# Group 0's merges in two parts and group 1 inverted whole, in a delta-rule layer with two expert layers

### What is the reference?

```python
for t in range(S):                       # B, H = 4, 8; S = 768; D = 48
    y[:, :, t] = q_t @ state
    state = state + beta_t * outer(k_t, v_t - state^T k_t)     # k normalised
x = y as (3072, 384)
h = x @ w_in;  g = where(h >= 1, h, where(h <= -1, 0, (h + 1)**2 / 4));  x = g @ w_out
h = x @ w_in2; g = h * clip(h + 3, 0, 6) / 6;                            out = g @ w_out2
```

### What does the change do?

Group 0's merges (`merge_1`, `merge_2`, `merge_t`) and its coupling take a part k: parts 0 and 1 are the first and second 16 blocks of group 0, which belong to couples 0, 1 and 2, 3. Part 1's work is placed behind and between the first two couples. Group 1 is no longer merged (MERGED = 1): VectorE runs `whole_step` for it. `merge_t` multiplies two of the four partition quarters. The first sum of squares of group 1 is taken on VectorE ahead of the first merge. The last two Gram products of group 2 move from between the couples to behind the first two hidden products; loads, emptying of banks and shares of the inversion move along.

```diff
-MERGED = 2
+MERGED = 1
...
+        PART = [(0, 0, NU // 2), (0, NU // 2, NU), (1, 0, NU)]
+        def merge_bank(k):
+            return (hbank[0], ybank[1], Q)[k]
+        def turn_bank(k):
+            return (ybank[2], ybank[0], Q)[k]
...
 # DMA queue (chain_sync)
             load_norm(2)
-            load_gram(2 * GB + 2)
             load_chain(2)
             load_chain(3)
+            load_gram(2 * GB + 2)
             load_gram(2 * GB + 3)
+            load_chain(4)
+            load_chain(5)
             load_gram(2 * GB + 4)
             load_gram(2 * GB + 5)
-            load_chain(4)
-            load_chain(5)
             units_to(LEAD)
...
 # TensorE (chain_tensor)
-            merge_1(0, hbank[0])
-            merge_2(0, hbank[0])
-            e.wait_ge(gram_sb, 2 * GB)
-            merge_t(0, ybank[2])
-            first_cross_a()
+            merge_1(0)
+            merge_2(0)
+            first_cross_a(0)
+            merge_t(0)
+            e.wait_ge(mt_raw, GQ)
+            first_cross_b(0)
+            merge_1(1)
+            update_product(0)
+            update_product(1)
+            merge_2(1)
+            output_and_state(0)
+            output_and_state(1)
+            merge_t(1)
+            first_cross_a(1)
+            state_product(2)
+            state_product(3)
+            first_cross_b(1)
+            transpose_y(0)
+            transpose_y(1)
+            gram_to(2 * GB, ybank[0])
+            update_product(2)
+            update_product(3)
+            take(ybank[1])
+            keep_busy(4, ybank[1])
+            output_and_state(2)
+            output_and_state(3)
+            gram_to(2 * GB + 1, ybank[0])
             keep_busy(8, ybank[1])
-            e.wait_ge(mt_raw, GQ)
-            first_cross_b()
+            transpose_y(2)
+            transpose_y(3)
             keep_busy(8, ybank[1])
-            for q in range(0, GQ, 2):
...
+            for i in range(2):
+                units_to(1 + i)
+                gram_to(2 * GB + 2 + i, state_banks[i])
             e.wait_ge(gram_sb, 3 * GB)
-            for i, merge in enumerate((merge_1, merge_2, merge_t)):
-                units_to(MERGE1[i])
-                merge(1, Q)
             units_to(LEAD - 2)
...
 # ScalarE (chain_scalar)
+            merged_x(0)
+            first_cross_a(0)
+            merged_t(0)
+            merged_first(0)
             norm(1)
+            first_cross_b(0)
+            update_out(0)
+            update_out(1)
+            merged_x(1)
+            output(0)
+            output(1)
+            merged_t(1)
+            first_cross_a(1)
+            merged_first(1)
+            first_cross_b(1)
+            transposed(0)
+            transposed(1)
+            gram_out(2 * GB, ybank[0])
+            split_w(0)
...
+            split_w(1)
+            units_to(2)
+            gram_out(2 * GB + 2, state_banks[0])
+            gram_out(2 * GB + 3, state_banks[1])
             units_to(3)
             norm(2)
-            units_to(MERGE1[1])
-            merged_x(1)
-            units_to(MERGE1[2])
-            merged_t(1)
             units_to(LEAD - 2)
...
 # VectorE (chain_vector)
-                    a, b = GQ * g - (5.4 if g == 2 else 4.6), GQ * g - 0.9
+                    a, b = GQ * g - 4.6, GQ * g - 0.9
...
-                                if inv_at[0] == 1:
-                                    fill_share(1, 0.90 + 0.10 * (at[0] + more), 20)
-                                else:
-                                    fill_at(phase_of(at[0]) + more / 5)
+                                fill_share(1, 0.50 + 0.50 * (at[0] + more) / (LEAD - 2), 20)
...
+            norm_half(1, 0)
             merge_1(0)
-            fill_share(1, 0.01)
-            norm_half(1, 0)
             norm_half(1, 1)
             norm_root(1)
+            fill_share(1, 0.01)
             norm(1)
+            merge_1(1)
...
             units_to(1)
-            finish(1)
             norm_half(2, 0)
             units_to(2)
             norm_half(2, 1)
             norm_root(2)
-            units_to(MERGE1[0])
-            merge_1(1)
-            units_to(MERGE1[0] + 1)
+            units_to(4)
             norm(2)
             units_to(LEAD - 2)
+            finish(1)
...
 # GpSimd (chain_gpsimd)
             squares(2, 1)
-            zero_tb(2)
             units_to(LEAD - 2)
             scale_v(GQ)
+            zero_tb(2)
```

More of the change, by code:

```diff
@@ L32 @@
 LEAD = 12
-MERGE1 = (3, 5, 7)
 def gated_delta_then_two_mlps(nc, gram_in, chain_in, k_block, beta, consts, w_mlp1, w_mlp2, out):
@@ L131, in gated_delta_then_two_mlps @@
         Q = bank("Q")
+        state_banks = [PR[:, i, :] for i in range(2)]
         con_ld, kq_ld, v_ld = sem("con_ld"), sem("kq_ld"), sem("v_ld")
@@ L230, in values, with columns, merged_or, first_of @@
             return vn2 if second(q) else vn
[L232 to L238, removed]
+        PART = [(0, 0, NU // 2), (0, NU // 2, NU), (1, 0, NU)]
+        def columns(bank, k):
+            g, lo, hi = PART[k]
+            return bank[:, QC * lo:QC * hi].rearrange("p (u c) -> p u c", c=QC)
+        def merge_bank(k):
+            return (hbank[0], ybank[1], Q)[k]
+        def turn_bank(k):
+            return (ybank[2], ybank[0], Q)[k]
+        def merged_or(q, sem_merged, sem_whole):
+            g = q // GQ
+            if g < MERGED:
+                return (sem_merged, q // 2 + 1 if g == 0 else 3)
+            return (sem_whole, g - MERGED + 1)
+        def first_of(q):
+            return q % GQ == 0 or q == GQ // 2
+        def coupling(q, first):
+            if q < GQ // 2:
+                return [first[:, i, 128 * q:128 * q + 128] for i in range(2)]
+            return [ybank[1][:, 256 * i + 128 * (q - 2):256 * i + 128 * (q - 2) + 128] for i in range(2)]
         def batches(ap, q):
@@ L373, in state_product @@
                 e.wait_ge(yt_sb, q if q >= GQ else q - 1)
-                e.wait_ge(x12_sb, q + 1)
+                e.wait_ge(x12_sb, q + 1 if q >= GQ else 2)
                 P, rows = rooms(q)[0], rows_of(q)
@@ L403, in chain_tensor, with merge_1 @@
             quads = [slice(HC * i, HC * i + HC) for i in range(4)]
[L405 to L409, removed]
+            def merge_1(k, blocks=None):
+                g, lo, hi = PART[k]
+                bank = merge_bank(k)
+                blocks = blocks or range(lo, hi)
+                if blocks[0] == lo:
+                    e.wait_ge(x16_rdy, g + 1)
+                    take(bank)
+                for u in blocks:
                     for a in quads:
@@ L412, in merge_1, with merge_2, merge_t @@
                                      start=True, stop=True)
[L413 to L421, removed]
+                if blocks[-1] == hi - 1:
+                    m.then_inc(m1_mm, 1)
+                    filled(bank, m1_sb, k + 1)
+            def merge_2(k, blocks=None):
+                g, lo, hi = PART[k]
+                bank = merge_bank(k)
+                blocks = blocks or range(lo, hi)
+                if blocks[0] == lo:
+                    take(bank)
+                    e.wait_ge(t16_rdy, g + 1)
+                    e.wait_ge(m1_sb, k + 1)
+                for u in blocks:
                     for a in quads:
                         m = e.matmul(bank[a, QC * u:QC * u + QC], TH[a, u, :], Fm[a, u, :], start=True, stop=True)
-                m.then_inc(m2_mm, 1)
-                filled(bank, xm_rdy, g + 1)
-            def merge_t(g, bank):
+                if blocks[-1] == hi - 1:
+                    m.then_inc(m2_mm, 1)
+                    filled(bank, xm_rdy, k + 1)
+            def merge_t(k):
+                g, lo, hi = PART[k]
+                bank = turn_bank(k)
                 take(bank)
-                e.wait_ge(xm_rdy, g + 1)
-                for u in range(NU):
-                    for a in quads:
+                e.wait_ge(xm_rdy, k + 1)
+                for u in range(lo, hi):
+                    for a in quads[::2]:
                         m = e.matmul(bank[a, QC * u:QC * u + QC], XH[g % 2][a, u, HC:C],
@@ L435, in merge_t, with first_cross_a, first_cross_b @@
                 m.then_inc(mt_mm, 1)
-                filled(bank, tm_rdy, g + 1)
-            def first_cross_a():
-                e.wait_ge(xm_rdy, 1)
+                filled(bank, tm_rdy, k + 1)
+            def first_cross_a(k):
+                e.wait_ge(xm_rdy, k + 1)
                 e.wait_ge(gram_sb, 2 * GB)
-                for q in range(GQ):
+                if k:
+                    take(ybank[1])
+                for q in (2 * k, 2 * k + 1):
+                    for i in range(2):
+                        for p in range(NP):
+                            for a in (0, 64):
+                                u = unit_of(q, i, p)
+                                m = e.matmul(coupling(q, HB)[i][a:a + HC, HC * p:HC * p + HC], KO[0][a + HC:a + C, u, :],
+                                             XH[0][a + HC:a + C, u, HC:C], start=True, stop=True)
```

(116 more changed lines are left out.)

### Where does the old version spend its time?

The page is one execution under the profiler, slowest core; times in us unless marked ns, Lnnn a source line. Parts: engine busy times, 40 slices in busy tenths (PEclk is TensorE's granted clock), DMA queues, the critical chain, the costliest instruction groups (busy, mean ns, idle before and its releaser), DMA issues.

```text
span 1085.8 us, 27093 instructions
## 1 busy us (share of the span) xinstructions
PE 1030.5 (95%) x12112; PEld 842.1 (78%) x12112; DVE 637.1 (59%) x1178; ACT 475.4 (44%) x900; POOL 110.4 (10%) x86
## 2 busy tenths in 40 slices
PE   6598789899999999999999999999999999999998
PEld 6487667777777777787787788888888888888886
DVE  7455598868776875777343455644544545444443
ACT  6245555555455555444544366432322332232322
POOL 1203223300000001000000044300000000000000
PEclk8689899999999999999999999999999999999999
DMA  8036454666666555565565488100000000000000
GB/s 312 4 120 219 156 209 151 217 232 180 189 175 196 174 166 154 158 174 165 167 182 150 133 289 273 34 1 0 30 1 30 1 30 1 1 30 1 30 1 29
DMA packets 44051, 129.21 MB, mean 119 GB/s; under 512 B 5408, under 2 KB 6048, under 8 KB 43936
## 3 DMA queue, kind: packets, MB, share of 16 engines
q1 hardware_dynamic: 43936, 127.49, 37.2%
HBM read 110.17 MB, written 17.30 MB: 117 GB/s over the span
## 4 chain that ended last, share of the span: by engine, by line
PE 86%; DVE 5%; ACT 4%; issue 2%; DMA 2%; SPq 0%; POOL 0%; ACTq 0%; DVEq 0%
PE ybank L1386 7%; PE ybank L1391 7%; PE ybank L1387 7%; PE ybank L574 5%; PE HB L559 5%; PE HB L560 4%; PE HB L561 4%; PE ybank L575 4%; PE ybank L579 4%; PE HB L1372 4%; PE HB L1373 4%; PE HB L1371 4%; PE Q L506 2%; DMA wraw<-w_mlp 2%; PE PR L1373 2%
## 5 line engine op out<-in xcount | busy, mean ns | idle before, releaser
L1465 DVE SCALAR_TENSOR_TENSOR gf<-ua,ub 128x512 f32<-128x512 f32 x96 | 66.5, 693 | 196.0 <-ACT ub L1424 196.0
L574 PE MATMUL ybank<-ghi,wpair 128*128 128x512 f32 x240 | 101.5, 423 | 10.2 <-DVE ghi L1117 7.4
L559 PE MATMUL HB<-xhi,wpair 128*128 128x512 f32 x240 | 100.0, 417 | 0.0
L1114 DVE TENSOR_TENSOR gf<-ua,HB 128x512 f32<-128x512 f32 x80 | 54.5, 681 | 74.4 <-ACT ua L802 73.9
L560 PE MATMUL HB<-xlo,wpair 128*128 128x512 f32 x240 | 94.9, 395 | 0.0
L561 PE MATMUL HB<-xhi,wpair 128*128 128x512 f32 x240 | 94.8, 395 | 0.0
L575 PE MATMUL ybank<-ghi,wpair 128*128 128x512 f32 x240 | 94.7, 394 | 0.0
L1423 ACT ACTIVATE ua<-HB 128x512 f32<-128x512 f32 x48 | 28.7, 598 | 141.4 <-PE HB L1373 141.4
L800 ACT ACTIVATE ua<-HB 128x512 f32<-128x512 f32 x80 | 47.7, 596 | 95.7 <-PE HB L561 95.3
L1470 DVE TENSOR_TENSOR glo<-gf,ghi 128x512 fp32r<-128x512 f32 x112 | 85.2, 761 | 3.9
L1386 PE MATMUL ybank<-ghi,w2hi 128*128 128x512 f32 x216 | 84.1, 389 | 0.0
(11 more groups left out here) (223 smaller groups left out, 2313.0 us busy)
## 6 DMA issues: line engine op xcount, KB each, us to landing
wpair<-wsplit SPq DMA_DIRECT2D x160, 384.0 KB, 3.2
kc<-chain_in SPq DMA_DIRECT2D x24, 896.0 KB, 6.5
wraw<-w_mlp SPq DMA_DIRECT2D x32, 384.0 KB, 5.0
wsplit<-wpair SPq DMA_DIRECT2D x16, 768.0 KB, 5.3
kblk<-k_block SPq DMA_DIRECT2D x6, 768.0 KB, 6.2
out_t<-x SPq DMA_DIRECT2D x6, 768.0 KB, 3.3
kg<-gram_in SPq DMA_DIRECT2D x16, 256.0 KB, 3.3
x<-gram_in SPq DMA_DIRECT2D x2, 768.0 KB, 6.1
```

The source lines that it names most:

```text
L559: e.matmul(hbank[F % 2][:, :], wh[:, 0, c], xhi[x][:, k, :], start=k == 0, stop=False)
L574: e.matmul(ybank[k][:, :], wh[:, 1, c], ghi[F % 2][:, :], start=f == 0, stop=False)
L1465: e.scalar_tensor_tensor(gi[:, :], ua[i][:, :], 6.0, ub[i][:, :], ALU.min, ALU.mult)\
```

### What were the times without the change?

| | before |
| --- | --- |
| time, median of 3 | 1090.39 us (1090.23 to 1095.22) |
| the profiled execution: own time / span | 1087.66 us / 1085.8 us |
| granted TensorE clock, mean | 0.978 |
| TensorE matmul busy | 1030.5 us, 95% |
| VectorE busy | 637.1 us, 59% |
| ScalarE busy | 475.4 us, 44% |
| GpSimd busy | 110.4 us, 10% |

### What happened to the run time?

New time over old: 1.0075, so slower.

The changed kernel took 1099.33 us (median of 4, 1098.57 to 1100.11) against 1090.31 us: ratio 1.0075, 95% interval 1.0055 to 1.0095. It is 9 us slower. The profiled execution took 1098.57 us with a span of 1096.7 us, 10.9 us above that of before; the profiled execution of the kernel before took 1087.66 us, less than its median.

The account below looks back on a forecast made before the run. Up to about 92 us the kernel was taken to run one chain through TensorE and the engines emptying its banks. Sum: 1090.4 - 14 - 4 + 4, about 1076.5 us; range 1067 to 1088.

Parts of the forecast that it names:

- nothing net inside its first half: First expert tile: group 1's merges go (8.1 us busy, 6.7 us idle), not counted as gain against some 15 us idle.
- 4 us given and 4 us taken: After the tile's start: 4 us back later, and 4 us of delay allowed at the group's first coupling.
- The first update 16 us sooner: Group 0's merges to first state update: 576 instead of 1,024 records ahead, two fillers dropped; some 16 us sooner.
- The tile 14 us sooner: Start of the first expert tile: about 14 us sooner, the second part lengthening the stretch between couple pairs by about 2.
- The idle before the first projection: First tile: TensorE waits for Gram banks emptied behind two weight splits; some 15 us, about what group 1's merges occupied.
- and 4 us back later: After the idle before the first projection: 4 us regained later, entered in the sum as -4.
- VectorE's extra 20 us, with 4 us of delay at the first coupling: Group 1 inverted whole on VectorE: about 20 us more, mostly in idle time; 4 us of delay at its first coupling.
- The way to the slower side: Projection idle grows to 25 us and whole inversion holds the coupling 15 us: 1097 us; chance of slower 0.09.

### Why was the prediction wrong?

The forecast was 1076.5 us, 14 us faster, by this sum: 14 us gained before the first expert tile, nothing net inside its first half, 4 us given and 4 us taken. Measured were 9 us slower.

**The main cause.** Splitting group 0's merges, without the rest of the change, gave 1084.0 us, ratio 0.9947, a gain of about 6 us. The rest, group 1 inverted whole on VectorE and two Gram products moved into the first tile, brought two new losses, and together they cost about 14 us. The first loss is that group 2's inversion starts late: VectorE is given group 1's inversion in the first twelve units of the tile and takes up group 2 only at group 1's first couple, at 146 us in place of 123. That start held back by itself, on top of the split merges and with group 1 still merged on TensorE, took the ratio from 0.9947 to 1.0031, about 9 us: TensorE then waits 8.6 us in place of 3.1 for VectorE's state sums, and its clock was lower in that stretch (0.90 against 0.94). The second loss is that TensorE's first projection waits 14.2 us for two Gram banks that ScalarE empties behind two weight splits; with only that emptying moved forward in the changed kernel, the ratio fell from 1.0075 to 1.0026, about 5 us. The sum, 0.9947 with 0.0084 and 0.0049, is 1.0080, against 1.0075 measured for the whole change; each term is uncertain by 0.002 to 0.004, so that the sum comes so close is in part luck. Which loss is the larger is open: by the stages of the changed kernel's own profile the wait for the banks costs 8 us and the late start 6. A kernel with both mended was not run.

**The first update 16 us sooner.** Right, and a little low: it came 18.7 us sooner, at 47.6 us.

**The tile 14 us sooner.** This term was mis-sized: 4.1 us. The step that failed is that the stretch between the two pairs of couples would lengthen "by about 2 us", for which no working was given; it grew by 12.1 us, from 14.6 to 26.7. The second part's merges and coupling are not removed but moved into it: 693 matmul records in place of 430. The busy time of each group of records divides the 12 us roughly. The 320 records of the second part kept TensorE busy for about 8.2 us and came with 1.8 us of waits; fillers and a Gram product of about 4.4 us went out. By these numbers some 6.5 us are left, an estimate, for the couples' own records and the Gram product that stayed, which ran at a granted clock of 0.50 in place of 1.00. The clock was at half from 32.8 to 77.2 us, and before from 34.4 to 61.7. With the fillers taken out of the kernel before, the first couples' 257 records took 9.1 in place of 6.7 us at the half clock, and the kernel's time did not change. With 12 fillers put into the changed kernel the clock rose for only 3.4 us, and TensorE then waited 2.8 us. How much of the 6.5 us is clock and how much is waiting inside the couples was not settled.

The net gain up to the second update was 6.6 us: 41.3 us in place of 47.9 from the first merge on, with 1,268 records in place of 1,486. The mean is almost the same, 32.6 and 32.2 ns a record, but it hides two opposite changes: TensorE was busy longer for a record (27.4 against 24.4 ns) and idle less (5.2 against 7.8 ns).

**The idle before the first projection.** Its mechanism and size were right: 15 us forecast, 14.2 us measured. The step that failed is that it would be about what group 1's merges had occupied in that tile, "and 4 us back later". From tile start to group 1's first state product the changed kernel took 55.4 us against 47.3. The merges' records and the waits ahead of them went, but the late Gram products came in, so TensorE's busy time fell only by 4.7 us while its idle time grew by 12.8. Beside the 14.2 us for the banks, TensorE waited 6.1 us for VectorE's gates there, against 2.4 before.

**VectorE's extra 20 us, with 4 us of delay at the first coupling.** The amount was right (19 us of busy time), but it is not the amount that costs. With 62 of group 1's elimination steps left out, the time fell by about 1 us, uncertain by some 4; and whole inversion with the banks emptied sooner (1.0026) stands where merging on TensorE with the late group 2 stands (1.0031). The delay at the first coupling was about 1 us: 9.0 us from state product to update, against 8.0. What the prediction did not see at all is that group 1 took the place that group 2's inversion had held in VectorE's list. The forecast had no term for it. That loss falls after the first couple, in a stretch where TensorE's records and busy time are those of before, and which took 97.6 us against 91.6.

**The way to the slower side.** 1097 us was named, by an idle of 25 us and a coupling held for 15 us by group 1's inversion. The time came out near that by luck: the idle was 14 us, the coupling was hardly held, and what was lost instead was the gain before the tile and group 2's start.

### What carries over to other kernels?

When work moves to an engine that has idle time, ask what it pushes back in that engine's own list. Here an inversion that started 18 us late cost about 9 us, one group later, while leaving out most of the added inversion gave back about 1 (each uncertain by some 4). When work is moved behind the first event of a chain, price it at the point that sets the next stage: 18.7 us at the first update were 4.1 us at the tile. Where a product is moved behind other work, look at the engine that empties its bank, and at what stands ahead of it there.

### What did the runs show of the hardware?

- From the first merge to the second update, in which most records are of 32 x 32 tiles, TensorE needed about 32 ns a record, waits included, at a mean clock of 0.71 before the change and at 0.50 after it. Within a run without a wait the spacing is lower, and it follows the clock. In the changed kernel 128 records of the first merge took 1.90 us, 14.8 ns each, at 0.50; in the kernel before 175 records of group 1's first merge took 1.64 us, 9.4 ns each, at 1.00:

```profile
33.39 1.90 PE L440 MATMUL HB<-XH,KD 32*32 32x16 f32 x128 [4.09 <-DVE XH L1010]
100.20 1.64 PE L411 MATMUL Q<-XH,KD 32*32 32x16 f32 x175
```

  The Trainium skill gives a start-to-start floor of about 25 ns for small matmuls ("TensorE: Matmul & The Clock Gate", section "Wait — 56ns, not 53.3ns?"). A matmul in full fp32 is two records here, so one matmul took 29.7 ns at the lower level and 18.7 ns at the higher. The measurement decides: a run whose matmuls go to separate 32 x 32 tiles in turn goes below that floor.
- The granted clock was 1.2 or 2.4 GHz (0.50 or 1.00). In the changed kernel it fell at 32.8 us, while TensorE stood idle for 4.1 us ahead of the first merge, and it stayed at the lower level while TensorE was mostly busy: from 47.6 to 74.3 us TensorE was busy 23.6 of 26.7 us, at 0.50 throughout.
- A VectorE add of 128 x 60 elements took 1.84 us at 158.14 us of the changed kernel, where one of the same size had taken 0.22 us at 128.56 us. Over the same time GpSimd ran a subtraction, 1.84 us from 158.07 us on. The same pair is seen at 119 us (an add of 1.85 us beside 1.85) and at 123 us (1.91 us beside 2.17). So the add, which began just after the subtraction, was held until about its end. The one at 158 us stands in the row of steps ahead of the state sum for which TensorE waited 4.7 us.
